# The gate of the first product by one ScalarE table operation, with the loops of the kernel written out

### Which function is being tuned?

```python
scores = scale * np.matmul(q, k.transpose(0, 1, 3, 2))      # batch 4, heads 8, seq 576, head_dim 64
thresh = np.max(scores, axis=-1, keepdims=True) - tau
scores = np.where(scores >= thresh, scores, -1000000000.0)
attn = np.exp(scores - np.max(scores, axis=-1, keepdims=True))
attn = attn / (np.sum(attn, axis=-1, keepdims=True) + 1e-09)
x = np.matmul(attn, v)                                      # as (2304, 512) after the transpose
h = x @ w_in                                                # d_ff 2048
sp = np.where(h > 20.0, h, np.log1p(np.exp(np.minimum(h, 20.0))))
g = h * np.tanh(sp)
x = g @ w_out
a = x @ w_a                                                 # d_ff 1536
b = x @ w_b
return (a * b @ w_out).astype(np.float32)
```

### What does the change do?

The gate becomes one activation with the function Mish, read from PSUM into `m_g`, of which there are now two buffers; the rounding copy on ScalarE and the subtraction on VectorE stay. The exp, the ln, the second exp and six VectorE operations of each block (the guard among them) go, with their semaphores. ScalarE loads the table set "mish" once, before the first block. The `HB` buffer of a block is now freed by its Mish operation. Every loop over pairs of heads or over chunks, on all five engines, is written out as straight code, so that waits counted from a loop register become waits on constants.

```diff
@@ -286,7 +283,7 @@
                     pe.wait_ge(s_lo, 2)
                 score(0, 0, t, True)
             score(1, 1, 0, True)
-            with pe.Fori(0, PAIRS // 2 - 1) as i:
+            for i in range(0, PAIRS // 2 - 1):
                 pair(2 * i, 0, i, TILES)
                 pair(2 * i + 1, 1, i, TILES)
             pair(PAIRS - 2, 0, PAIRS // 2 - 1, TILES - 1)
...
@@ -316,7 +313,7 @@
                 if f == 0:
                     pe.wait_ge(s_xl, c + 1)
                 if later(F - 3):
-                    pe.wait_ge(s_hn, F - 3)
+                    pe.wait_ge(s_mish, F - 3)
                 project(HB[f % 4][:, 0:CH], W1, 2 * f).then_inc(s_h, 1)
 
             def y_step(c, f, first):
...
@@ -496,47 +493,36 @@
                 if t in (2, 3):
                     split_hi(1, 1, 0, t - 2)
             exp_tile(1, 0)
-            with act.Fori(0, PAIRS // 2 - 1) as i:
+            for i in range(0, PAIRS // 2 - 1):
                 for par in range(2):
                     pair(2 * i + par, par, (i // KD, i % KD), TILES, i + 1)
             pair(PAIRS - 2, 0, (1, KD - 1), TILES - 1, None)
             pair(PAIRS - 1, 1, (1, KD - 1), 0, None)
 
-            def exp_h(F, f):
+            def mish_of(F, f):
 
                 act.wait_ge(s_h, F + 1)
-                if later(F):
-                    act.wait_ge(s_n, F)
-                act.activation(m_u[:], HB[f % 4][:, 0:CH], ACT.Exp).then_inc(s_u, 1)
+                if later(F - 1):
+                    act.wait_ge(s_gl, F - 1 + 1)
+                act.activation(m_g[f % 2][:], HB[f % 4][:, 0:CH], ACT.Mish).then_inc(s_mish, 1)
 
             def g_hi_of(F, f):
-                if later(F + 1):
-                    act.wait_ge(s_g, F + 1 + 1)
+                act.wait_ge(s_mish, F + 1)
                 if later(F - 3):
                     act.wait_ge(s_y, F - 3)
-                act.activation(g_hi1[f % 4][:], m_g[:], ACT.Copy).then_inc(s_gh, 1)
+                act.activation(g_hi1[f % 4][:], m_g[f % 2][:], ACT.Copy).then_inc(s_gh, 1)
 
             def ff1_chunk(c, first, last):
-
 
                 for f in range(NF1):
                     F = NF1 * c + f
-                    act.wait_ge(s_n, F + 1)
-                    if later(2 * F):
-                        act.wait_ge(s_e, 2 * F)
-                    act.activation(m_r[:], m_n[f % 2][:], ACT.Ln, bias=2.0).then_inc(s_ln, 1)
-                    if f:
-                        g_hi_of(F - 1, f - 1)
-                    act.wait_ge(s_ln, F + 1)
-                    act.activation(m_r[:], m_r[:], ACT.Exp, scale=-1.0).then_inc(s_r, 1)
+                    if f < NF1 - 1:
+                        mish_of(F + 1, f + 1)
+                    elif not last:
+                        mish_of(F + 1, 0)
+                    g_hi_of(F, f)
                     if f == 0 and not first:
                         y_out(c - 1)
-                    if f < NF1 - 1:
-                        exp_h(F + 1, f + 1)
-                    else:
-                        g_hi_of(F, f)
-                        if not last:
-                            exp_h(F + 1, 0)
                     if first:
                         for q in (AHEAD1 + 2 * f, AHEAD1 + 2 * f + 1):
                             if q < NW1:
@@ -552,9 +538,10 @@
                 for d in range(KD):
                     act.activation(x_chunk(c)[:, d, :], YB[d][:, 0:CH], ACT.Copy).then_inc(s_yev, 1)
 
-            exp_h(0, 0)
+            act.preload_act_table_set("mish")
+            mish_of(0, 0)
             ff1_chunk(0, True, False)
-            with act.Fori(1, NCH - 1) as c:
+            for c in range(1, NCH - 1):
                 ff1_chunk(c, False, False)
             ff1_chunk(NCH - 1, False, True)
 
...
@@ -688,55 +674,14 @@
 
             def g_lo_of(F, f):
                 dve.wait_ge(s_gh, F + 1)
-                sub(g_lo1[f % 4][:], m_g[:], g_hi1[f % 4][:].bitcast(f32)).then_inc(s_gl, 1)
-
-            def guard_u(F):
-                dve.wait_ge(s_u, F + 1)
-                dve.tensor_scalar(m_u[:], m_u[:], math.exp(20.0), None, ALU.min).then_inc(s_cl, 1)
-
-            def n_of(F, f):
-                dve.wait_ge(s_cl, F + 1)
-                dve.scalar_tensor_tensor(out=m_n[f % 2][:], in0=m_u[:], scalar=2.0, in1=m_u[:],
-                                         op0=ALU.add, op1=ALU.mult).then_inc(s_n, 1)
-
-            def hn_of(F, f):
-                dve.wait_ge(s_n, F + 1)
-                if later(F):
-                    dve.wait_ge(s_g, F + 1)
-                dve.scalar_tensor_tensor(out=m_hn[:], in0=m_n[f % 2][:], scalar=-1.0, in1=HB[f % 4][:, 0:CH],
-                                         op0=ALU.mult, op1=ALU.mult).then_inc(s_hn, 1)
+                sub(g_lo1[f % 4][:], m_g[f % 2][:], g_hi1[f % 4][:].bitcast(f32)).then_inc(s_gl, 1)
 
             def ff1_chunk(c, last):
 
-
                 for f in range(NF1):
-                    F = NF1 * c + f
-                    dve.wait_ge(s_r, F + 1)
-                    if later(F):
-                        dve.wait_ge(s_g, F + 1)
-                    dve.scalar_tensor_tensor(out=m_e[:], in0=m_n[f % 2][:], scalar=2.0, in1=m_r[:],
-                                             op0=ALU.add, op1=ALU.mult).then_inc(s_e, 1)
-                    if f < NF1 - 1:
-                        guard_u(F + 1)
-                    dve.wait_ge(s_e, 2 * F + 1)
-                    dve.scalar_tensor_tensor(out=m_e[:], in0=m_e[:], scalar=2.0, in1=m_r[:],
-                                             op0=ALU.subtract, op1=ALU.mult).then_inc(s_e, 1)
-                    if f < NF1 - 1:
-                        n_of(F + 1, f + 1)
-                    dve.wait_ge(s_e, 2 * F + 2)
-                    if later(F):
-                        dve.wait_ge(s_gl, F + 1)
-                    dve.tensor_tensor(m_g[:], m_hn[:], m_e[:], ALU.mult).then_inc(s_g, 1)
-                    if f < NF1 - 1:
-                        hn_of(F + 1, f + 1)
-                    g_lo_of(F, f)
+                    g_lo_of(NF1 * c + f, f)
                     if f == NF1 - 2:
                         x_lo_of(0 if last else c + 1, c + 1)
-                if not last:
-                    F = NF1 * c + NF1
-                    guard_u(F)
-                    n_of(F, 0)
-                    hn_of(F, 0)
 
             def weight_lo(q):
                 dve.wait_ge(s_whi, q + 1)
@@ -747,10 +692,7 @@
             x_lo_of(0, 0)
             for q in range(EARLY, AHEAD1):
                 weight_lo(q)
-            guard_u(0)
-            n_of(0, 0)
-            hn_of(0, 0)
-            with dve.Fori(0, NCH - 1) as c:
+            for c in range(0, NCH - 1):
                 ff1_chunk(c, False)
             ff1_chunk(NCH - 1, True)
 
...
@@ -816,7 +758,7 @@
             scale(1, 1, 0)
             split_lo(1, 1)
             normalise(0, 0, 0)
-            with pool.Fori(0, PAIRS // 2 - 1) as i:
+            for i in range(0, PAIRS // 2 - 1):
                 for par in range(2):
                     p = 2 * i + par
                     scale(p + 2, par, i + 1)
```

### What does the profiler show before the change?

The page is one execution under the profiler, slowest core; times in us unless marked ns, Lnnn a source line. Parts: engine busy times, 40 slices in busy tenths (PEclk is TensorE's granted clock), DMA queues, the critical chain, the costliest instruction groups (busy, mean ns, idle before and its releaser), DMA issues.

```text
span 1259.2 us, 20444 instructions
## 1 busy us (share of the span) xinstructions
PE 1189.6 (94%) x6680; PEld 1034.1 (82%) x6680; DVE 772.7 (61%) x1576; ACT 588.3 (47%) x1197; POOL 320.4 (25%) x273
## 2 busy tenths in 40 slices
PE   4989899998988899999999999999999999999998
PEld 3655555565547789999999999899999999999997
DVE  7898888888867988788888889622112121211211
ACT  4777777786765555454544455532212121121211
POOL 5575765667534510000000003460000000000000
PEclk7999999999989999999999999999999999999999
DMA  7223223141122310000000001230000000000000
GB/s 171 49 48 92 51 72 72 48 96 48 52 72 74 93 35 1 1 0 0 0 0 0 0 9 60 83 110 10 26 1 26 0 25 0 0 25 0 26 1 26
DMA packets 24503, 47.18 MB, mean 37 GB/s; under 512 B 2320, under 2 KB 11536, under 8 KB 22544
## 3 DMA queue, kind: packets, MB, share of 16 engines
q1 hardware_dynamic: 24464, 46.67, 14.2%
HBM read 41.94 MB, written 4.72 MB: 37 GB/s over the span
## 4 chain that ended last, share of the span: by engine, by line
PE 61%; DVE 9%; issue 2%; POOL 1%; ACT 0%; DMA 0%; DVEq 0%; SPq 0%; ACTq 0%
PE AB L297 4%; PE OB L367 4%; PE BB L299 4%; PE OB L366 4%; PE AB L299 4%; PE AB L298 4%; PE BB L297 4%; PE BB L298 4%; PE OB L365 4%; PE YB L297 4%; PE YB L298 4%; PE YB L299 4%; PE HB L297 4%; PE HB L298 4%; PE HB L299 4%
## 5 line engine op out<-in xcount | busy, mean ns | idle before, releaser
L763 DVE TENSOR_TENSOR bc<-AB,bc 128x384 f32<-128x384 f32 x72 | 40.1, 557 | 263.5 <-ACT bc L569 263.5
L833 POOL TENSOR_TENSOR W<-stage,W 128x512 fp32r<-128x512 f32 x59 | 86.8, 1487 | 398.4 <-ACT W L420 398.3
L569 ACT ACTIVATE bc<-BB 128x384 f32<-128x384 f32 x72 | 35.3, 490 | 261.5 <-PE BB L299 258.5
L431 ACT ACTIVATE e_sb<-S,nmax 128x576 f32<-128x576 f32 (+1 forms) x157 | 116.4, 742 | 66.7 <-DVE nmax L604 65.8
L297 PE MATMUL YB<-g_hi,W 128*128 128x384 f32 x384 | 130.5, 340 | 17.1 <-DVE g_lo L683 16.9
L806 POOL TENSOR_SCALAR prob<-prob,rinv,fill 128x576 f32<-128x576 f32 (+1 forms) x160 | 133.4, 854 | 51.9 <-DVE rinv L634 45.4
L232 PE MATMUL S<-qk_hi 128*128 128x288 f32 x314 | 106.5, 353 | 40.4 <-DVE prob L620 32.3
L245 PEld LDWEIGHTS PT<-ident,prob 128*128 128x128 f32 (+1 forms) x720 | 91.2, 142 | 62.6 <-issue 34.2
L604 DVE TENSOR_REDUCE nmax<-S 128x1 f32<-128x576 f32 (+1 forms) x157 | 118.4, 754 | 36.2 <-PE S L233 36.2
L245 PE MATMUL PT<-ident,prob 128*128 128x128 f32 (+1 forms) x720 | 133.3, 285 | 4.2 <-POOL prob L806 2.1
L620 DVE SCALAR_TENSOR_TENSOR prob<-S,thr,e_sb 128x576 f32<-128x576 f32 (+1 forms) x157 | 127.2, 810 | 9.6 <-ACT e_sb L431 2.2
(11 more groups left out here) (77 smaller groups left out, 2662.3 us busy)
## 6 DMA issues: line engine op xcount, KB each, us to landing
stage<-w SPq DMA_DIRECT2D x68, 256.0 KB, 2.6
qk_raw<-qkT SPq DMA_DIRECT2D x30, 576.0 KB, 7.1
v_sb<-v SPq DMA_DIRECT2D x16, 320.0 KB, 2.9
out<-xT SPq DMA_DIRECT2D x18, 256.0 KB, 2.6
qk_raw<-qkT SPq DMA_DIRECT2D x4, 288.0 KB, 4.3
tau_sb<-tau SPq DMA_DIRECT2D x1, 0.5 KB, 4.0
```

Of the source, the lines that this page charges most:

```text
L431: act.activation(e_sb[t % 2][0:qn, :].rearrange("p (a s) -> p a s", a=2), scores_in(first, t)[0:qn, :, 0:HALF], ACT.Exp, bias=nmax[0:qn, t ...
L833: pool.tensor_tensor(w_slot(q, 1), stage[stage_of[q]][:], w_slot(q, 0).bitcast(f32), ALU.subtract).then_inc(s_wlo, 1)
```

### How long did it take before?

| | us |
|---|---|
| median of 3 executions | 1263.45 (1260.78 to 1263.96) |
| profiled execution | 1260.95, span 1259.2 |
| TensorE busy (PE) | 1189.6 (94%) |
| weight loads of TensorE (PEld) | 1034.1 (82%) |
| VectorE busy (DVE) | 772.7 (61%) |
| ScalarE busy (ACT) | 588.3 (47%) |
| GpSimd busy (POOL) | 320.4 (25%) |

### What was predicted before the run?

The prediction took TensorE to bound the kernel's second half, with the gate costing time only in two stretches. From 1263.45 us it took 21 for the gate and 3 for the loops: 1239.5 us, range 1229 to 1248.

### Did it help?

The edit saved 1.6% of the run time.

The kernel after takes 1241.6 us (median of 4 runs, 1240.35 to 1243.32) against 1262.6 us for the kernel before (4 runs, 1260.78 to 1263.96): 21.0 us less, a ratio of 0.9835 with a 95% interval of 0.9822 to 0.9849. Its profiled execution took 1243.32 us, with a span of 1241.5 us. The table cuts the two profiled spans by the first weight load for `HB` and the first for `AB`, which are the starts of the first and the second product on TensorE.

The account below looks back on a forecast made before the run.

Parts of the forecast that it names:

- the loss of the first chunk: From 381 to 470 us TensorE makes 412 matmuls where its pace gives 513, about 17.5 us lost.
- both stretches: 381 to 470 us and 780 to 800 us, where TensorE falls short of its pace: 17.5 and 3.3 us lost.
- The step: First product: the shorter gate takes back 21 us; in steady chunks it frees only engines TensorE does not wait for.
- the gate's term: The part of the forecast sum for the gate's change in the first product: 21 us less.
- 3 us for the written-out loops: In attention, waits computed from a register become constants: 3 us less, an estimate with wide bounds.
- The danger named: Long straight code in attention starves engines of instructions: 2 us in each of 14 looped pairs, 1270 us; slower 0.04.

### Why was the prediction right, and where its sum was not?

**The outcome.** The kernel went from 1262.6 to 1241.6 us, 21.0 us less, ratio 0.9835 (0.9822 to 0.9849). Two causes share it. The shorter gate takes 11.8 us: with the loops kept and only the gate exchanged the kernel took 1251.21 us where before took 1262.96. Writing out the loops takes 7.9 us: with that alone it took 1255.05 us. The forecast was 1239.5 us, faster, with a range of 1229 to 1248; time and direction came out as forecast, but by two errors of opposite sign: 9 us too much for the gate, 5 to 7 too little for the loops. That the sum came within 2.1 us is luck.

**Right: the gate costs time only where GpSimd works beside VectorE.** The forecast read the loss of the first chunk off the long VectorE operations in the chain of waits, 1.6 us each, that stood where GpSimd splits weights. With GpSimd's work of the first chunk taken away (ScalarE wrote plain copies instead, the remainders left out) and the old gate and the loops kept, the operation with two SBUF inputs fell from 1355 to 551 ns and the kernel to 1245.9 us, 17.1 us less; the forecast had put this stretch at 17.5. Each of GpSimd's two pieces a block had held up one VectorE operation by 1.1 us. With 384 VectorE operations added to the steady chunks of a kernel with the new gate the time stayed at 1235.27 us (1234.24 without) and the first product at 398.2 (398.1); with 96 added to the first chunk it rose to 1248.28, though there GpSimd was the one to starve and TensorE waited for weights.

**Right: the size of the loss in both stretches, 21 us.** The forecast added 17.5 us of the first chunk and 3.3 at the end of the first product. Once nothing else was in the way (next point), the first product took 398.1 us instead of 419.5, 21.4 us less, with TensorE busy all through.

**Wrong: that the gate's change gives back all of the 21 us and touches nothing in the steady chunks.** The step took the new code to leave the order of the work as it was. It does not: at the last block of a chunk ScalarE now does the Mish of the next chunk's first block ahead of the rounding copy that the last product of the old chunk needs. TensorE waits 8.0 us in five places, 1.6 us each, one at each chunk boundary, and the first product is 407.4 us long. With the copy put ahead of that Mish the waits were gone, the first product took 398.1 us and the kernel 1234.24 us. So the gate's term was worth 12.1 us in the profile, not 21: 9.3 us of it were given back at the boundaries. The order could be read in the diff; the forecast used only the counts of operations.

**Wrong in size: 3 us for the written-out loops.** They are worth 7.9 us alone and 9.6 us on top of the new gate (1251.21 against 1241.6). The forecast put the gain in TensorE's waits for VectorE's masks, 32.3 us in the kernel before; these fell only to 31.2 with the loops alone written out and to 30.5 in the kernel after. Three parts are seen. A pair of heads at full clock takes 21.25 us instead of 21.45, over the 14 looped pairs 2.8 us. The granted clock fell to half, 1.2 GHz, for 3.4 us once in every 44.4 us pass of the looped attention, 6 times between 60 and 340 us in the kernel before and 7 in others with the loops kept, and 2 to 5 times in the kernels without loops; each costs about 1.5 us, so one to five fewer are 1.5 to 7.5 us. And TensorE stops 0.4 us at each of four passes in the second product, 1.7 us. For the new gate with and without loops the three make 2.8 + 3 x 1.5 + 1.7 = 9.0 us of the 9.3 between the profiled spans; for the old gate 2.8 + 4 x 1.5 + 1.7 = 10.5 us where the spans differ by 8.8. So the last part is an estimate, and counts of single executions vary. No single engine is to blame: with TensorE's attention loop alone written out the kernel took 1261.9 us, with VectorE's alone 1262.31, with ScalarE's alone 1263.99, with the four that feed TensorE 1258.21, each against 1262 to 1263. Why the clock falls in every pass of the looped kernel and not in every pass of the other is not settled: the loops repeat the same pattern of work in step with it, but nothing was run that moves the pattern alone. What is shown is the count, in one execution of each kernel.

**The danger named, straight code that starves the engines, did not come.** The packets that bring instructions rose from 39 to 79 (0.51 to 1.08 MB, two queues) and no stage became longer.

The Trainium skill, page "Runtime: NRT & Kernel Launch", section "Instruction fetch mechanics", says that straight code is streamed ahead with its cost mostly hidden, while a taken branch can force a fetch. The first half agrees with the trace here, where attention took 377.2 us against 381.0 with more packets; of the second the trace shows only a stop of 0.4 us at TensorE's branches in the second product, and no row shows whether a fetch stands behind it.

### What carries over to other kernels?

Where an engine's operations are three times as long in one stretch as in the next, look for the engine that works beside it: what a shorter chain is worth is decided there, and 384 VectorE operations in the other chunks were free. When operations are replaced, read the new order at the seams (last block of a chunk, first of the next) against the order of the engine that consumes them; the one swap of two calls was worth 7.4 us in the medians and 9.3 in the first product. And a sum that lands on the time is no proof of its terms: time each half of a two-part change by itself.

### What did the runs show of the hardware that was not expected?

- Back-to-back independent VectorE operations with two SBUF inputs can hold GpSimd off for long: two 128x512 subtractions took 12.2 us each, where the median was 1.49. In the old gate VectorE was the one to wait: one of its operations for each piece, 1.65 us instead of 0.55. The old gate's operations depend on each other and some have one input in PSUM; which of these differences turns the contention round was not tried.
- In looped attention the granted clock fell to 0.51 for 3.4 us once in each 44.4 us pass, 14 or 15 matmuls where the written-out kernel made 23 or 24 in the same window. TensorE waits for its feeders in every pass. From 385 to 1250 us the clock of these two kernels shows 1.00, also in the waits of 2.1 us of the first chunk; five of the other kernels show one or two more stretches at half clock in their products.
- Loops on engines that only feed TensorE cost 0.2 us in 21.45 for a pair. Written out one engine at a time, they gave 0.09 (VectorE) and nothing (ScalarE) of it; TensorE's own loop alone gave 0.09 too.
